# The clip of a quadratic ramp: one pass moved from VectorE to ScalarE, and two comparisons fused

## The chip, the cores and the metric

The kernel runs on one core of a Trainium2 chip. The metric is the device time of one execution in microseconds. The core has a matrix engine (TensorE, PE in the profile, with PEld for its weight loads), VectorE (DVE), ScalarE (ACT), GpSimd (POOL) and a queue that issues DMAs (SyncE, SP). The engines run their own instruction lists in order and meet through semaphores.

## What is computed

A two-step attention over 8 batches of 576 tokens gives x (4608 x 512). A gated layer follows, `(silu(x @ w_gate) * (x @ w_val)) @ w_out`, and then the layer that the change touches:

```python
h = x @ w_in                     # 4608 x 2048
g = where(h >= 1, h, where(h <= -1, 0, (h + 1)**2 / 4))
out = g @ w_out                  # 4608 x 512, fp32
```

The function g, called the ramp here, is 0 below -1, h above 1, and a parabola between.

## The kernel before, in words

The first 765 us are the attention and the gated layer, woven together; the change doesn't touch them. The ramp stage comes after, and makes the rest of the span.

Every fp32 matrix is cut in two parts, a high one (rounded to the type TensorE multiplies fast, a Copy on ScalarE) and a low one (the difference, a subtraction on VectorE or GpSimd), and each product is three matmuls: high by high, low by high, high by low.

The 4608 tokens of the ramp stage are six blocks of 768, each as two halves of 384. The 2048 hidden features are 16 tiles of 128, taken as 8 pairs. For one pair of feature tiles and one block, h consists of four 128 x 384 tiles (the four quarters). They are made by Strassen's scheme with seven products (P1 to P7) of 6 matmuls each in place of eight, so some results are the sum of two PSUM contents. ScalarE copies one of the two to SBUF (`kept`, line 716), VectorE adds the other to it (`total`, line 883). Then each quarter, numbered t, goes through the ramp, with two buffers each of `total` and `clip` in turn (t % 2):

- step `first`: VectorE clips `total` to [-1, 1] into `clip` (line 889), ScalarE makes ((clip + 1)/2) squared in place (line 722, with a bias tile `half`).
- step `second`, issued one quarter later on every engine: VectorE takes the maximum of that and `total` (line 897, into `g3l`), ScalarE cuts the high part `g3h` (line 730), GpSimd the low part `g3l` (line 968).
- step `unit`: TensorE multiplies g's quarter with `w_out`, 9 matmuls of 512 columns, into six PSUM banks that stay for the block.

The order of the steps is written out by the class `Order` (`ramp`, lines 231 to 296, and `passes`, lines 208 to 218) and every engine walks the same list, taking its own part of each step. TensorE's list for a pair q is: P1, unit (q-1,0), P2, P6, unit (q-1,1), P5, P7, unit (q-1,2), P3, unit (q-1,3), P4. In the second pair of a block unit (q-1,0) stands behind P6. P2, P5 and P4 start a PSUM bank anew and so wait for a sum on VectorE: P2 for the fourth quarter of the pair before, P5 for the first quarter, P4 for the third.

Between these steps stand the preparations: the four mixes (VectorE, lines 851 to 857), the high cuts (ScalarE, lines 693 to 699) and the low cuts (GpSimd, lines 953, 959, 963) of the next pair's `w_in`; in the first block also the cuts of `w_out` (ScalarE line 735, VectorE line 903, GpSimd line 974). In the last pair of each block and at the start of the next, seven chunks of the next block's x are cut: `xh` on ScalarE (line 709) and `xl` on VectorE (line 872), where a chunk has 128 x 768 elements. P1 of a pair waits for the first of its weight cuts on GpSimd (L953), P6 for the second (L959). At a block's end ScalarE and VectorE each copy three output banks to SBUF (`o_sb`).

Of the kernel before, what the change touches and what calls it, by code (L numbers as in the profile page):

```python
# [7 lines left out]
ALU = mybir.AluOpType  # L8
ACT = mybir.ActivationFunctionType
AX = mybir.AxisListType  # L10

P = 128
# [29 lines left out]
TT = 384  # L42
# [6 lines left out]
GR = 6  # L49
# [15 lines left out]
class Order:  # L65
# [165 lines left out]
    def ramp(self):  # L231
# [68 lines left out]
        "recip2 a_ready turned2 at_kept built g_hi g_lo a_hi a_lo wo_hi wol_cut gate_val tanh silu y_ready "  # L300
# [3 lines left out]
        "stored_dve stored_act out0 out1 out2 out3").split()  # L304


def program(nc, qT, kT, v, pT, w_gate, w_val, w_out, w2_in, w2_out, out):
    x3_dram = nc.dram_tensor("x3_scratch", (P, KM, TOK), F32, kind="Internal").ap()
    order = Order()
    with ExitStack() as ctx, ExitStack() as gated_mem, ExitStack() as attention_mem:  # L310
# [6 lines left out]
        def right(name, shape, dt=F32, mem=ctx):  # L317
            return mem.enter_context(nc.sbuf_tensor(name, shape, dt, side="right"))
# [49 lines left out]
        o_sb = [right(f"o_sb{n}", [P, BANK]) for n in range(NO)]  # L368
        right("behind_o_sb", [P, 256])
        kept = [right(f"kept{n}", [P, TT]) for n in range(4)]  # L370
        total, clip = ([right(f"{name}{n}", [P, TT]) for n in range(2)] for name in ("total", "clip"))
        x_raw, xl = [[x] for x in right_pair("xl0", [P, 7, 2, TT])]
        xh = right("xh", [P, 7, 2, TT], F32R)
        half = sb("half", [P, 1])
# [234 lines left out]
        def scalar(e):  # L609
            q = Queue(e, sems)  # L610
            for name, *args, j in order.steps:
# [89 lines left out]
                elif name == "cut_x_hi":  # L701
                    b, c = args
                    x = X_OF[PRODUCTS[c]]
                    attention_done(q)
                    q.wait_ge("product", made(NPAIR * b - 1, PRODUCTS[c]))
                    q.wait_ge("x_in", 48 * (b + 1))
                    if x > 2:
                        q.wait_ge("mixed_x", 4 * b + x - 2)
                    e.activation(xh[:, x, :, :], x_raw[b % 2][:, x, :, :], ACT.Copy).then_inc(sems["x_hi"], 1)
                elif name == "keep":  # L710
                    n, c = args
                    product = ("P1", "P6", "P5", "P7")[c]
                    gated_done(q)
                    q.wait_ge("sum", 4 * n - (3, 1, 2, 0)[c])
                    q.wait_ge("product", made(n, product))
                    e.activation(kept[c][:, :], bank[1 if c == 2 else 0][:, 0:TT], ACT.Copy).then_inc(sems["kept"], 1)  # L716
                elif name == "first":
                    n, k = args
                    t = 4 * n + k
                    q.wait_ge("const", 4)  # L720
                    q.wait_ge("clip", t + 1)
                    e.activation(clip[t % 2][:, :], clip[t % 2][:, :], ACT.Square, bias=half[:, :], scale=0.5  # L722
                                 ).then_inc(sems["quad"], 1)
                elif name == "second":
                    n, k = args
                    t = 4 * n + k
                    if t >= GR:
                        q.wait_ge("unit", used(t - GR))
                    q.wait_ge("g", t + 1)
                    e.activation(gh[t % GR][:, :], ramp_raw[t % GR][:, :], ACT.Copy).then_inc(sems["gh"], 1)  # L730
                elif name == "cut_wo3":
                    n, c = args
                    f = pair(n)[c]
                    q.wait_ge(f"wo3_in{n % 4}", 32 * (n // 4 + 1))
                    e.activation(woh3[:, f, :], wo3_raw[:, f, :], ACT.Copy).then_inc(sems["wo3_hi"], 1)
                elif name == "store":
                    b, h = args
                    for n in range(NX3):
                        q.wait_ge(f"x3_{n}", 16 * (B * HALVES // NX3))
                    for c in range(JT):  # L740
                        s = place(b, JT * h + c)
                        if s % 2 == 0:
                            continue
                        q.wait_ge(f"out{s % NO}", 16 * (s // NO))
                        q.wait_ge("unit", used(4 * NPAIR * (b + 1) - 1 - h) - JT + c + 1)
                        e.activation(o_sb[s % NO][:, :], acc2[JT * h + c][:, :], ACT.Copy
                                     ).then_inc(sems["stored_act"], 1)

        def vector(e):
            q = Queue(e, sems)  # L750
            e.memset(v_in[0:D, KT - 1, :], 0.0).then_inc(sems["const"], 1)
            for name, *args, j in order.steps:
# [121 lines left out]
                elif name == "sum":  # L874
# [3 lines left out]
                    if t == 0:  # L878
# [3 lines left out]
                    q.wait_ge("g", t - 1)  # L882
                    e.tensor_tensor(total[t % 2][:, :], bank[0 if k == 1 else 1][:, 0:TT], kept[(0, 2, 1, 3)[k]][:, :],  # L883
                                    ALU.add).then_inc(sems["sum"], 1)
                elif name == "first":
                    n, k = args
                    t = 4 * n + k
                    q.wait_ge("sum", t + 1)
                    e.tensor_scalar(clip[t % 2][:, :], total[t % 2][:, :], -1.0, 1.0, ALU.max, ALU.min  # L889
                                    ).then_inc(sems["clip"], 1)  # L890
                elif name == "second":
                    n, k = args
                    t = 4 * n + k
                    if t >= GR:
                        q.wait_ge("unit", used(t - GR))
                    q.wait_ge("quad", t + 1)
                    e.tensor_tensor(ramp_raw[t % GR][:, :], clip[t % 2][:, :], total[t % 2][:, :], ALU.max  # L897
                                    ).then_inc(sems["g"], 1)
                elif name == "cut_wo3" and args[1]:
                    n, c = args  # L900
                    f = pair(n)[c]
# [190 lines left out]
```

## Time and profile before

| | |
|---|---|
| time, median of 3 runs | 1550.74 us (1549.94 to 1552.88) |
| the profiled execution | 1550.07 us |
| its span, first to last instruction | 1548.3 us |
| granted TensorE clock, mean | 0.994 |
| TensorE busy | 1501.0 us, 97% |
| VectorE busy | 1047.6 us, 68% |
| ScalarE busy | 708.9 us, 46% |
| GpSimd busy | 670.6 us, 43% |

Busy is the time in which the engine has an instruction at work, so an instruction that is held while it waits for a resource counts as busy for all that time; idle is the time ahead of an instruction that waits at a semaphore, and the profile names what released it. The chain of waits follows the last instruction back to what released it, step by step.

### The profile page before, as it was taken

To read this page: it belongs to the slowest core of one execution; us is meant where nothing else is said; L and a number is where in the kernel's file an instruction comes from. 1 tells how busy PE (TensorE), PEld (TensorE's weight loads), DVE (VectorE), ACT (ScalarE), POOL (GpSimd) and SP (SyncE) were. 2 spreads that over 40 slices of the span, in tenths; PEclk is the share of its full clock that TensorE was granted. 3 is DMA by queue.
4 is the path that set the end of the run, shared out by engine and by line. 5 is a ranking of instruction groups with operands and counts; after the bars stand their busy time and mean duration, and the time that the engine had idled before them with its cause. 6 is when DMAs were issued, how large, how long until landed. Compare 5 with 4: busy or idle time off the path is not lost.

```text
span 1548.3 us, 27316 instructions
## 1 busy us (share of the span) xinstructions
PE 1501.0 (97%) x10520; PEld 1344.6 (87%) x10520; DVE 1047.6 (68%) x1935; ACT 708.9 (46%) x1529; POOL 670.6 (43%) x641
## 2 busy tenths in 40 slices
PE   5999999999999999999999989999999999999999
PEld 3899898989899898899888879888988988998987
DVE  3565665756556565657677787786787778778674
ACT  3533333333433333334355655565555455456544
POOL 1532232312213232233266656555655655655554
PEclk8999999999999999999999999999999999999999
DMA  9524343334432432232232130122103013112101
GB/s 323 172 87 145 118 131 102 111 128 134 143 119 87 145 112 87 81 115 96 87 108 55 41 108 29 42 68 77 34 28 123 28 41 107 30 41 69 41 28 41
DMA packets 151489, 141.75 MB, mean 92 GB/s; under 512 B 9536, under 2 KB 138560, under 8 KB 151360
## 3 DMA queue, kind: packets, MB, share of 16 engines
q1 hardware_dynamic: 151360, 140.01, 27.8%
q8 instruction: 84, 1.38, 0.4%
q14 instruction: 45, 0.37, 0.1%
HBM read 121.11 MB, written 18.87 MB: 90 GB/s over the span
## 4 chain that ended last, share of the span: by engine, by line
PE 82%; DVE 9%; ACT 4%; issue 2%; POOL 1%; DMA 1%; SPq 0%; DVEq 0%; ACTq 0%
PE bank L453 75%; PE bank L537 3%; DVE total L883 2%; DVE xl L872 1%; DVE g3l_raw L897 1%; DVE clip L889 1%; ACT g3h L730 1%; DVE wi_lo_raw L857 1%; PE bank L487 1%; PE bank L467 1%; ACT kept L716 1%; DVE g_lo L811 1%; PE bank L476 1%; PE bank L504 1%; ACT clip L722 1%
## 5 line engine op out<-in xcount | busy, mean ns | idle before, releaser
L946 POOL TENSOR_TENSOR yl<-yl_raw,yh 128x288 fp32r<-128x288 f32 x192 | 154.7, 806 | 464.6 <-ACT yh L684 464.6
L968 POOL TENSOR_TENSOR g3l<-g3l_raw,g3h 128x384 fp32r<-128x384 f32 x192 | 206.5, 1076 | 317.5 <-ACT g3h L730 317.5
L453 PE MATMUL bank<-xh,wi_hi 128*128 128x384 f32 x672 | 229.5, 342 | 22.5 <-DVE total L883 16.4
L453 PE MATMUL bank<-yh,woh 128*128 128x288 f32 x768 | 238.6, 311 | 0.0
L679 ACT ACTIVATE yl_raw<-bank 128x288 f32<-128x288 f32 x192 | 78.8, 410 | 339.9 <-PE bank L453 339.9
L453 PE MATMUL bank<-a_hi,g_hi 128*128 128x288 f32 x768 | 229.1, 298 | 0.0
L453 PE MATMUL bank<-xl,wi_hi 128*128 128x384 f32 x672 | 227.0, 338 | 0.0
L453 PE MATMUL bank<-a_hi,g_lo 128*128 128x288 f32 x768 | 226.8, 295 | 0.0
L453 PE MATMUL bank<-a_lo,g_hi 128*128 128x288 f32 x768 | 226.7, 295 | 0.0
L453 PE MATMUL bank<-xh,wi_lo 128*128 128x384 f32 x672 | 226.5, 337 | 0.0
L453 PE MATMUL bank<-wo3h,g3l 128*128 128x512 f32 x576 | 226.5, 393 | 0.0
L453 PE MATMUL bank<-yl,woh 128*128 128x288 f32 x768 | 226.3, 295 | 0.0
L883 DVE TENSOR_TENSOR total<-bank,kept 128x384 f32<-128x384 f32 x192 | 106.1, 553 | 177.3 <-ACT kept L716 134.1
L453 PE MATMUL bank<-yh,wol 128*128 128x288 f32 x768 | 226.0, 294 | 0.0
L453 PE MATMUL bank<-wo3h,g3h 128*128 128x512 f32 x576 | 226.0, 392 | 0.0
L453 PE MATMUL bank<-wo3l,g3h 128*128 128x512 f32 x576 | 225.1, 391 | 0.0
L817 DVE SCALAR_TENSOR_TENSOR yl_raw<-yl_raw,bank 128x288 f32<-128x288 f32 x192 | 86.8, 452 | 181.2 <-ACT yl_raw L679 180.9
L722 ACT ACTIVATE clip<-clip,half 128x384 f32<-128x384 f32 x192 | 118.2, 616 | 199.3 <-DVE clip L889 199.3
L453 PEld LDWEIGHTS bank<-yh,woh 128*128 128x128 f32 x768 | 144.2, 188 | 39.9 <-POOL yl L946 30.2
L453 PEld LDWEIGHTS bank<-xh,wi_hi 128*128 128x128 f32 x672 | 126.5, 188 | 40.8 <-issue 23.7
L897 DVE TENSOR_TENSOR g3l_raw<-clip,total 128x384 f32<-128x384 f32 x192 | 159.0, 828 | 0.3 <-ACT clip L722 0.3
L453 PEld LDWEIGHTS bank<-a_hi,g_hi 128*128 128x128 f32 x768 | 144.8, 188 | 13.2 <-DVE yl_raw L817 12.7
(87 smaller groups left out, 2990.8 us busy)
## 6 DMA issues: line engine op xcount, KB each, us to landing
w_raw<-w_gate SPq DMA_DIRECT2D x48, 512.0 KB, 3.6
w_raw<-w_val SPq DMA_DIRECT2D x48, 512.0 KB, 4.6
wi_raw<-w_in SPq DMA_DIRECT2D x96, 256.0 KB, 3.2
k_in<-kT SPq DMA_DIRECT2D x16, 576.0 KB, 5.6
q_in<-qT SPq DMA_DIRECT2D x16, 576.0 KB, 7.1
x_scratch<-x SPq DMA_DIRECT2D x16, 576.0 KB, 3.4
out<-o_sb SPq DMA_DIRECT2D x36, 256.0 KB, 2.3
v_in<-v_rows SPq DMA_DIRECT2D x8, 1024.0 KB, 7.3
```

The lines of the kernel that those rows point to most:

```text
L453: done = e.matmul(out, a, b, start=first and c == 0, stop=last and c == n - 1, skip_group_check=again)
L467: done = e.matmul(ps[par][t * M:(t + 1) * M, 0:HALF], p_in[x % 2][rows, t, :], k_in[rows, t, h * HALF:(h + 1) * HALF], start=True, stop=True)
L476: done = e.transpose(ps[:, n * P:(n + 1) * P], w1[par][:, at:at + P], ident[:, :])
L487: done = e.matmul(ps[t * M:(t + 1) * M, par * D:par * D + D], wT[par][:, kt, t * M:(t + 1) * M], v_in[:, kt, head * D:head * D + D], start ...
L537: done = e.matmul(ps[par][t * M:(t + 1) * M, :], pp[x % 2][rows, t, :], w[rows, t, :], start=True, stop=True)
L679: e.activation(y[s % YH][:, :], bank[j % NBANK][:, 0:HALF], ACT.Tanh, scale=0.5).then_inc(sems["tanh"], 1)
L722: e.activation(clip[t % 2][:, :], clip[t % 2][:, :], ACT.Square, bias=half[:, :], scale=0.5).then_inc(sems["quad"], 1)
L817: e.scalar_tensor_tensor(yy[:, :], yy[:, :], 1.0, bank[j % NBANK][:, 0:HALF], ALU.add, ALU.mult).then_inc(sems["silu"], 1)
L883: e.tensor_tensor(total[t % 2][:, :], bank[0 if k == 1 else 1][:, 0:TT], kept[(0, 2, 1, 3)[k]][:, :], ALU.add).then_inc(sems["sum"], 1)
L897: e.tensor_tensor(ramp_raw[t % GR][:, :], clip[t % 2][:, :], total[t % 2][:, :], ALU.max).then_inc(sems["g"], 1)
L946: e.tensor_tensor(yl[s % YH][:, :], y[s % YH][:, :], yh[s % YH][:, :].bitcast(F32), ALU.subtract).then_inc(sems["yl"], 1)
L968: e.tensor_tensor(gl[t % GR][:, :], ramp_raw[t % GR][:, :], gh[t % GR][:, :].bitcast(F32), ALU.subtract).then_inc(sems["gl"], 1)
```

## The change

ScalarE no longer waits for a clip: it reads `total` itself and makes root = Relu(total/2 + 1/2), then squares root in place. VectorE has no step `first` any more, and its step `second` makes, in one instruction, the minimum of the squared root with 1 and then the maximum with `total`. The buffers `clip` are now called `root`, as is their semaphore. ScalarE's Relu waits for `g` of two quarters before, which frees the buffer, and the Square waits for the Relu.

```diff
@@ scalar, step "first"
-                    q.wait_ge("clip", t + 1)
-                    e.activation(clip[t % 2][:, :], clip[t % 2][:, :], ACT.Square, bias=half[:, :], scale=0.5
-                                 ).then_inc(sems["quad"], 1)
+                    q.wait_ge("g", t - 1)
+                    q.wait_ge("sum", t + 1)
+                    e.activation(root[t % 2][:, :], total[t % 2][:, :], ACT.Relu, bias=half[:, :], scale=0.5
+                                 ).then_inc(sems["root"], 1)
+                    q.wait_ge("root", t + 1)
+                    e.activation(root[t % 2][:, :], root[t % 2][:, :], ACT.Square).then_inc(sems["quad"], 1)
@@ vector
-                elif name == "first":
-                    n, k = args
-                    t = 4 * n + k
-                    q.wait_ge("sum", t + 1)
-                    e.tensor_scalar(clip[t % 2][:, :], total[t % 2][:, :], -1.0, 1.0, ALU.max, ALU.min
-                                    ).then_inc(sems["clip"], 1)
                 elif name == "second":
...
                     q.wait_ge("quad", t + 1)
-                    e.tensor_tensor(ramp_raw[t % GR][:, :], clip[t % 2][:, :], total[t % 2][:, :], ALU.max
-                                    ).then_inc(sems["g"], 1)
+                    e.scalar_tensor_tensor(ramp_raw[t % GR][:, :], root[t % 2][:, :], 1.0, total[t % 2][:, :], ALU.min,
+                                           ALU.max).then_inc(sems["g"], 1)
```

## Rows read from the trace of the kernel before

**Rows 1.** The page, part 1: busy us (share of the span) xinstructions.

```profile
PE 1501.0 (97%) x10520; PEld 1344.6 (87%) x10520; DVE 1047.6 (68%) x1935; ACT 708.9 (46%) x1529; POOL 670.6 (43%) x641
```

**Rows 2.** Chain of waits, from 755 us on: start us, us, what.

```profile
913.71 96.27 PE bank L453 x477
...
1042.71 95.84 PE bank L453 x477
```

**Rows 3.** Waits of TensorE, 755 to 1549: us in total, times, longest.

```profile
PE bank L453 <- DVE total L883: 16.4, 13, 1.7
...
PE bank L453 <- POOL wi_lo L959: 2.3, 5, 0.5
```

**Rows 4.** Groups by line, ScalarE then VectorE: xcount | busy us, mean ns | idle before.

```profile
L722 ACT ACTIVATE clip<-clip,half 128x384 f32<-128x384 f32 x192 | 118.2, 616 | 199.3 <-DVE clip L889 199.3
...
L617 ACT ACT_TABLE_LOAD x1 | 1.3, 1283 | 0.7 <-PEq L1087 0.7
...
L838 DVE TENSOR_TENSOR x<-bank,x 128x288 f32<-128x288 f32 x320 | 124.7, 448 | 28.4 <-PE bank L453 27.7
...
L821 DVE SCALAR_TENSOR_TENSOR yl_raw<-yl_raw,bank 128x288 f32<-128x288 f32 x192 | 87.2, 454 | 20.8 <-PE bank L453 0.5 <-DVE yl_raw L817 0.5
```

**Rows 5.** Lines L889 and L897 by themselves: ns min/median/max, first, last.

```profile
L889 DVE TENSOR_SCALAR clip<-total x192: 359/742/1510, 766.8 to 1537.2; 128x384 f32<-128x384 f32 x192
...
L897 DVE TENSOR_TENSOR g3l_raw<-clip,total x192: 543/549/1656, 772.5 to 1538.4; 128x384 f32<-128x384 f32 x192
```

**Rows 6.** Timeline of VectorE in one passage: start us, us, instruction [idle before].

```profile
1016.60 0.56 DVE L883 TENSOR_TENSOR total<-bank,kept 128x384 f32<-128x384 f32 x1 [2.83 <-ACT kept L716]
...
1017.47 0.55 DVE L897 TENSOR_TENSOR g3l_raw<-clip,total 128x384 f32<-128x384 f32 x1
1017.94 2.64 DVE L872 TENSOR_TENSOR xl<-xl_raw,xh 128x768 fp32r<-128x768 f32 x2
1020.50 0.55 DVE L883 TENSOR_TENSOR total<-bank,kept 128x384 f32<-128x384 f32 x1
1021.08 0.85 DVE L889 TENSOR_SCALAR clip<-total 128x384 f32<-128x384 f32 x1
...
1024.88 0.55 DVE L883 TENSOR_TENSOR total<-bank,kept 128x384 f32<-128x384 f32 x1
...
1030.84 0.55 DVE L883 TENSOR_TENSOR total<-bank,kept 128x384 f32<-128x384 f32 x1
```

**Rows 7.** Timeline of ScalarE, the same passage.

```profile
1011.09 0.49 ACT L716 ACTIVATE kept<-bank 128x384 f32<-128x384 f32 x1 [0.96 <-PE bank L453]
1012.46 0.62 ACT L722 ACTIVATE clip<-clip,half 128x384 f32<-128x384 f32 x1 [0.88 <-DVE clip L889]
...
1015.72 0.85 ACT L716 ACTIVATE kept<-bank 128x384 f32<-128x384 f32 x2
1017.59 0.62 ACT L722 ACTIVATE clip<-clip,half 128x384 f32<-128x384 f32 x1 [1.02 <-DVE clip L889]
1018.11 0.53 ACT L730 ACTIVATE g3h<-g3l_raw 128x384 fp32r<-128x384 f32 x1
...
1020.01 1.14 ACT L699 ACTIVATE wi_hi<-wi_lo_raw 128x512 fp32r<-128x512 f32 x2
```

**Rows 8.** Timeline of GpSimd, the same passage.

```profile
1018.72 1.05 POOL L968 TENSOR_TENSOR g3l<-g3l_raw,g3h 128x384 fp32r<-128x384 f32 x1 [3.37 <-ACT g3h L730]
1019.73 1.99 POOL L953 TENSOR_TENSOR wi_lo<-wi_raw,wi_hi 128x512 fp32r<-128x512 f32 x1
...
1041.25 1.41 POOL L959 TENSOR_TENSOR wi_lo<-wi_lo_raw,wi_hi 128x512 fp32r<-128x512 f32 x1
```

**Rows 9.** Timeline of TensorE, the same passage: the matmuls after its three waits.

```profile
1021.20 0.41 PE L453 MATMUL bank<-xh,wi_hi 128*128 128x384 f32 x1 [0.84 <-DVE total L883]
...
1031.54 0.41 PE L453 MATMUL bank<-xh,wi_hi 128*128 128x384 f32 x1 [1.53 <-DVE total L883]
...
1042.71 0.44 PE L453 MATMUL bank<-xh,wi_hi 128*128 128x384 f32 x1 [0.48 <-POOL wi_lo L959]
```

More of the change, by code:

```diff
@@ L370, in program @@
         kept = [right(f"kept{n}", [P, TT]) for n in range(4)]
-        total, clip = ([right(f"{name}{n}", [P, TT]) for n in range(2)] for name in ("total", "clip"))
+        total, root = ([right(f"{name}{n}", [P, TT]) for n in range(2)] for name in ("total", "root"))
         x_raw, xl = [[x] for x in right_pair("xl0", [P, 7, 2, TT])]
```

2 rows, old and new, of the table SEMS are left out of this document.

## The prediction

> **What bounds the kernel now.** I read the page's busy shares first: TensorE works 97% of the span [rows 1]. A change on ScalarE and VectorE can only give back time in which TensorE waits, so I looked for that. The diff touches the ramp stage alone (from 766 us on). The chain of waits shows it as long stretches of TensorE, one per block: 477 matmuls in 95.84 us, 0.2009 us each, while two such stretches start 129.00 us apart (913.71, 1042.71) [rows 2]. A block has 624 matmuls (8 pairs of 78), so 125.4 us of work: some 3.5 us are lost per block, and there are five passages between blocks. The waits of TensorE give the cause: 16.4 us for VectorE's sum `total` (13 times), 2.3 us for GpSimd's weight cut L959 (5 times) [rows 3]. Inside a block TensorE does not wait. The prize is about 17 us, and any time gained on VectorE elsewhere is worth nothing.
>
> In a passage VectorE is the late one. Call the last pair of a block q, its quarters 0 to 3, the next pair q'. VectorE's sums come at 1016.60 (q,1), 1020.50 (q,2), 1024.88 (q,3) and 1030.84 (q',0), with no idle time ahead of the last three [rows 6]; TensorE restarts after the sums at 1021.20 and 1031.54, with 0.84 and 1.53 us of idle time, and at 1042.71 after 0.48 us for GpSimd [rows 9]. The extra work is the cutting of the next block's x (`xl`, some 0.87 us each: two took 2.64 us, 0.97 of it held up, as shown below [rows 6]).
>
> The lengths vary: the clip takes 359 to 1510 ns, the maximum 543 to 1656 ns on the same tile [rows 5]. The timelines show why: the clip of 1021.08 ends at 1021.93, just after GpSimd's L953 (1021.72); the second `xl` of 1017.94 ends at 1020.58, 0.81 us after `g3l` (1019.77); L953, begun at 1019.73, ends 1.14 us after that `xl` [rows 6, 8]. So GpSimd's operations and VectorE's with SBUF operands alone go one at a time, in turn when both wait. The sum, which reads PSUM, isn't held.
>
> **The change, part by part.** (a) 192 clips go. Alone one costs 0.36 us [rows 5], and it has to wait for the sum, so from the start of the sum to that of the maximum it is 0.87 us (1016.60 to 1017.47) [rows 6]. Without it the maximum, which reads the previous quarter's tiles, can follow the sum at the spacing of independent instructions, 0.47 us (1017.47 to 1017.94) [rows 6]. I write 0.48. That is 0.39 us less per quarter if nothing of GpSimd is in the way; where something is, the maximum waits in the clip's place.
>
> (b) The maximum becomes a scalar_tensor_tensor of the same two SBUF tiles. No row has that pair of operands. The nearest are L821, a scalar_tensor_tensor with one PSUM source, 454 ns, and L838, a tensor_tensor of the same shape, 448 ns [rows 4]: the same rate. So I take the maximum's 0.55 us [rows 5]; the lower end is no less than that. The upper end, if the operation ran at half rate, adds 384 elements again: L897's 0.549 us less the 0.15 us or so that doesn't grow (0.448 us at 288 elements, 0.549 at 384 gives 0.10 us per 96) is 0.40 us more.
>
> The Trainium skill speaks against this step: "Vector Engine (DVE) Microarchitecture Reference", section "Points that are easy to get wrong", says that this kind of instruction with two SBUF sources that aren't bf16 halves its throughput. No run so far shows it; by it the sum below loses 0.4 us at each maximum, and that is the first rival.
>
> (c) ScalarE gets 192 Relus of 128x384 with a bias tile, as the Square has now: 0.616 us [rows 4]. The Square then waits for the Relu's end: from Relu to Square it is no less than the 0.52 us of two instructions that don't wait for each other (1017.59 to 1018.11) and no more than its length and the 0.09 us of a hand-over to another engine (`g3h` ends at 1018.64, GpSimd starts at 1018.72), 0.71 [rows 7, 8]; I take 0.65, nearer to the second, since the Square does wait. Square to `g3h` stays 0.52. ScalarE is idle much of each pair: 118 us of squares for 192 units, and 199.3 us of idle time ahead of them [rows 4], so 192 x 0.65 = 125 us fits in the waits for the clip that go. No function table is a cost I expect: there is one load (1283 ns) in the whole span, though Copy, Exp, Tanh and Square alternate [rows 4].
>
> The Trainium skill's "ScalarE: Activation LUTs", section "Rules for kernel authors", gives relu, max and min to VectorE. In rows the price is 0.62 us on ScalarE for 0.36 us on VectorE; per element that is a loss, and it pays only because VectorE is the late engine in the passages.
>
> (d) The Relu's added wait for `g` is implied: that maximum stands ahead of the same quarter's sum in VectorE's queue. Behind the waiting Relu stand Square, `g3h`, cuts and `kept`; before, the same ones stood behind the clip's wait.
>
> (e) No DMA is moved, and the gated stage and the tail are untouched; at the tail the last `g3l` gets up to 0.3 us later, and 12 matmuls of an earlier unit lie between (I cost it nothing).
>
> **The sum, worked through one passage** (times as in the trace, 10xx.xx us):
> Quarter (q,0): the Square waited for the clip until 12.46. Now the Relu starts behind `kept` (11.09, on TensorE's time as before) at 11.47, and the Square at 12.12 [rows 7]. What follows on ScalarE moves 0.34 us up, and with it the two `kept` of 15.72 and the sum (q,1): 16.27 for 16.60.
> (q,1): maximum 16.75, `xl` 17.22 and 18.09. ScalarE: Relu 16.87, Square 17.52, `g3h` 18.04, so GpSimd asks at 18.65 (0.61 later, as 1018.11 to 1018.72), while the second `xl` is already at work. Before, GpSimd got in ahead of it (1018.72 against 1018.80) and held it 0.97 us. The sum (q,2) comes at 18.96, 1.54 us earlier, and TensorE's first stall is gone.
> (q,2): `g3l` of GpSimd until 19.98, the maximum until 20.39, L953 until 21.53, the third `xl` until 22.34, the fourth until 23.21, the sum (q,3) at 23.13. ScalarE is busy with two `xh` and two `wi_hi` until 20.98, so its Relu is 1.5 us behind the sum, `g3h` at 22.15 and `g3l` at 22.76, held until 24.1.
> (q,3): maximum until 24.51, L959 until 25.65, fifth `xl` until 26.46, `g3l` until 27.33, then the four mixes of the weights with one more L959 of 1.14 us between them; the sum (q',0) at 29.62 for 30.84. That is 1.2 us.
> So most of the 1.54 us stays, but the freed time is taken by GpSimd, whose 7 us of work here (three `g3l` of 1.0, three cuts of 1.3) now fall on VectorE's maxima and `xl` rather than on the clip. The stall ahead of TensorE's restart shrinks from 1031.54 to 1030.3, a gain of 1.2 us per passage.
> Then the cut L959 of the next pair, for which TensorE waits 0.48 us now: its `g3l` follows Relu and Square (1.2 us from the sum's end to `g3h`) on a ScalarE that also stores outputs, and now the maximum gets in between `g3l` and L959. I get its end at 1041.6 for 1042.66 [rows 8]; TensorE restarts at 1041.7 for 1042.71, so of the 1.2 us 1.0 is left.
> Five passages: 5.0 us. The profiled execution took 1550.07 us (span 1548.3, 1.8 around it): 1545.1. The median of the runs is 0.7 above the profiled execution, so 1545 to 1546; I say 1545, as the first block's start also waits for sums and may give 0.5.
>
> **Rivals.**
> 1. The fused maximum runs at half rate (above). Three maxima lie between the sums (q,1) and (q',0): 3 x 0.40 = 1.2 us, the whole gain. Time 1550 (1548.5 to 1552). For it: no row shows the operand pair. Against: L821 equals L838, and L897 with both sources in SBUF costs what one in PSUM does (549 against L883's 0.55).
> 2. The ScalarE-GpSimd line takes over and it gets slower: from the sum's end to `g3h` it is 1.2 us (0.04 + 0.65 + 0.52) where an unblocked clip gave 0.95 (1017.16 to 1018.11) [rows 6, 7], so `g3l` and the cuts L953 and L959 queued behind come 0.25 to 0.65 us later, and TensorE's P1 and P6 wait for those. It decides where the cut's slack is under 0.25 us: the five waits for L959 [rows 3] and the pairs of the first block, where ScalarE also cuts w_out. Price: 5 x 0.65 + 7 x 0.3 = 5.4 us, with no relief if GpSimd's turns eat the VectorE gain: 1555. For it: ScalarE 1.5 us behind in (q,2). Against: inside the passages a later VectorE stall covers it, and where the clip was held (median 0.74 us [rows 5]) the new line is no longer than the old one.
> 3. The order of turns falls better than I worked out and both large stalls go: 0.84 + 1.53 per passage, 5 x 2.4 = 12 us, 1538. For it: 3.5 us per block are there to be had. Against: GpSimd's 7 us fill what is freed.
> 4. Relu needs another table than Square: two loads of 1.28 us per unit, 490 us on ScalarE, some 300 us slower. One load for four functions speaks against it; I give it 1%.
>
> **How the numbers follow.** Forecast (3.1 to 8 us faster) 0.55; rival 1 0.14; rival 2 0.13; rival 3 0.10; rival 4 0.01; a gain of my kind that is smaller (under 3.1 us) 0.07. What a measurement of this kernel can tell from no change is about 0.2%, 3.1 us. Faster, under 1547.6: 0.55 + 0.10 = 0.65. Within: 0.14 + 0.07 = 0.21 (rival 1, the small gain). Slower: 0.13 + 0.01 = 0.14. The range goes from rival 3's 1538 to 1553, short of rival 2's full price; the forecast's own range is 1542 to 1547.5.
>
> **What would show it.** TensorE's waits for `total` fall from 16.4 to about 10 us and those for L959 rise from 2.3 to about 4; the sum after the second `xl` of a passage has lost its 0.97 us. VectorE's busy time falls by clearly less than the 143 us of clips, since maxima are held longer: their median rises over 549 ns while the minimum stays near 543. ScalarE's rises by 118 to 125 us. Wrong if the minimum of the new instruction is near 950 ns (rival 1), if TensorE has many new waits for GpSimd or `kept` (rival 2), if blocks still start 129.0 us apart, or under 126.5.

## The result: 12.9 us faster, where 5 were forecast

| | before | after |
|---|---|---|
| median | 1550.73 us | 1537.79 us |
| lowest to highest, 4 runs each | 1549.94 to 1552.88 | 1537.54 to 1538.94 |
| profiled execution, its span | 1550.07, 1548.3 us | 1537.86, 1536.0 us |
| after / before | | 0.9916 [0.9899, 0.9933] |

The kernel became faster, as forecast, but by 12.9 us instead of 5. The time lies 0.2 us below the range (1538 to 1553). TensorE had the same work in both (1501.0 and 1500.3 us busy), so the 12 us can only be waits. First the page's busy row and TensorE's waits of the kernel after; the columns are those of [rows 1] and [rows 3].

```profile
PE 1500.3 (98%) x10520; PEld 1345.8 (88%) x10520; DVE 888.9 (58%) x1743; ACT 799.6 (52%) x1721; POOL 669.9 (44%) x641
```

```profile
PE bank L453 <- DVE total L886: 7.0, 7, 1.3
PE bank L453 <- ACT kept L716: 2.1, 1, 2.1
PE bank L453 <- POOL wi_lo L956: 1.5, 5, 0.3
PE bank L453 <- issue: 0.6, 1, 0.6
PE bank L453 <- POOL wi_lo L950: 0.2, 1, 0.2
```

Lines have moved: `total` is L886 now, GpSimd's second weight cut L956, the fused maximum L894, Relu L723, Square L726. Waits for `total` fell from 16.4 us in 13 stalls to 7.0 in 7, and those for the second cut, which were to rise, fell from 2.3 to 1.5 us.

The chain of waits (start us, us, what) has one long stretch per block, as in [rows 2]:

```profile
907.96 97.27 PE bank L453 x483
...
1035.34 96.89 PE bank L453 x483
...
1416.69 113.16 PE bank L453 x558
```

These are TensorE's restarts after the second cut in the first, second and fifth passage. Before they were at 913.71, 1042.71 and 1428.93. The two restarts shown are 127.4 us apart for 129.0, over all four later blocks 127.2 for 128.8 in the mean. So TensorE was 5.8 us ahead after the first block, and it gained 6.5 us in the four later ones, 1.62 us in each on average. Nothing was gained behind the fifth passage: the restart there came 12.2 us earlier, and so did the span's end (12.3).

One passage of VectorE (compare [rows 6]): start us, us, instruction, idle before.

```profile
1010.30 0.56 DVE L886 TENSOR_TENSOR total<-bank,kept 128x384 f32<-128x384 f32 x1 [3.54 <-ACT kept L716]
1010.77 0.55 DVE L894 SCALAR_TENSOR_TENSOR g3l_raw<-root,total 128x384 f32<-128x384 f32 x1
1011.24 1.82 DVE L875 TENSOR_TENSOR xl<-xl_raw,xh 128x768 fp32r<-128x768 f32 x2
1012.98 0.55 DVE L886 TENSOR_TENSOR total<-bank,kept 128x384 f32<-128x384 f32 x1
...
1017.12 0.55 DVE L886 TENSOR_TENSOR total<-bank,kept 128x384 f32<-128x384 f32 x1
...
1023.66 0.55 DVE L886 TENSOR_TENSOR total<-bank,kept 128x384 f32<-128x384 f32 x1
```

From sum to sum it is 2.68, 4.14 and 6.54 us. The prediction worked out 2.69, 4.17 and 6.49; before it was 3.90, 4.38 and 5.96. The two `xl` took 1.82 us instead of 2.64, since GpSimd's `g3l` now asks at 1012.56, behind the second one's start. So from sum to sum the working held to 0.05 us. The miss is in what lies around these three distances. Here is ScalarE ahead of and in the passage, then TensorE with its two stalls (three in [rows 9]).

```profile
1005.25 0.49 ACT L716 ACTIVATE kept<-bank 128x384 f32<-128x384 f32 x1 [1.44 <-PE bank L453]
1005.64 0.61 ACT L723 ACTIVATE root<-total,half 128x384 f32<-128x384 f32 x1
1006.28 0.53 ACT L726 ACTIVATE root<-root 128x384 f32<-128x384 f32 x1
1006.71 0.51 ACT L733 ACTIVATE g3h<-g3l_raw 128x384 fp32r<-128x384 f32 x1
```

```profile
1024.35 0.42 PE L453 MATMUL bank<-xh,wi_hi 128*128 128x384 f32 x1 [1.18 <-DVE total L886]
1035.34 0.44 PE L453 MATMUL bank<-xh,wi_hi 128*128 128x384 f32 x1 [0.30 <-POOL wi_lo L956]
```

The Square takes 0.53 us where 0.62 were assumed, and `g3h` follows it after 0.43 instead of 0.52. The stall ahead of the restart is 1.18 us for 1.53; that for the second cut is 0.30 for 0.48. Lastly the two new instructions, the Square by group and the maximum by its line (min/median/max ns):

```profile
L726 ACT ACTIVATE root<-root 128x384 f32<-128x384 f32 x192 | 101.0, 526 | 6.1
```

```profile
L894 DVE SCALAR_TENSOR_TENSOR g3l_raw<-root,total x192: 542/669/1358, 772.4 to 1526.3; 128x384 f32<-128x384 f32 x192
```

What the prediction didn't look at is the first passage, around 900 us. The timeline of TensorE there, first of the kernel before, then of the kernel after:

```profile
886.06 0.44 PE L453 MATMUL bank<-xh,wi_hi 128*128 128x384 f32 x1 [0.75 <-ACT kept L716]
891.01 0.41 PE L453 MATMUL bank<-xh,wi_hi 128*128 128x384 f32 x1 [1.58 <-DVE total L883]
897.08 0.42 PE L453 MATMUL bank<-xh,wi_hi 128*128 128x384 f32 x1 [1.67 <-DVE total L883]
902.54 0.42 PE L453 MATMUL bank<-xh,wi_hi 128*128 128x384 f32 x1 [1.05 <-DVE total L883]
913.71 0.44 PE L453 MATMUL bank<-xh,wi_hi 128*128 128x384 f32 x1 [0.47 <-POOL wi_lo L959]
```

```profile
887.65 0.41 PE L453 MATMUL bank<-xh,wi_hi 128*128 128x384 f32 x1 [0.57 <-issue]
891.28 0.42 PE L453 MATMUL bank<-xh,wi_hi 128*128 128x384 f32 x1 [0.27 <-DVE total L886]
896.97 0.41 PE L453 MATMUL bank<-xh,wi_hi 128*128 128x384 f32 x1 [1.25 <-DVE total L886]
907.96 0.44 PE L453 MATMUL bank<-xh,wi_hi 128*128 128x384 f32 x1 [0.30 <-POOL wi_lo L956]
```

It has 5.5 us of stalls before, against 2.85 (0.84 + 1.53 + 0.48) in [rows 9], and 2.4 after.

Nor did it look at the pairs of the first block ahead of that passage. TensorE's waits of the kernel before have a line for GpSimd's first weight cut that [rows 3] leaves out; in the kernel after, the chain of waits has one stretch through all these pairs:

```profile
PE bank L453 <- POOL wi_lo L953: 0.8, 4, 0.3
```

```profile
776.85 99.91 PE bank L453 x495
```

The kernel before has four restarts there, at 825.24, 841.35, 857.46 and 873.60, where a pair's P1 waits for that cut, with 0.10 to 0.28 us of idle time. A restart costs more than its idle time: matmuls of 0.34 us otherwise start 0.17 us apart, and this overlap is lost.

### The profile page after: what moved, and what is told of

Read it like the earlier page. It is cut to its first block, busy times and chain, and to the rows that moved or that the text cites. A ratio compares the mean times of both kernels' runs of the same rounds, so it can differ in the third digit from the quotient of the medians.

```text
span 1536.0 us, 27175 instructions
## 1 busy us (share of the span) xinstructions
PE 1500.3 (98%) x10520; PEld 1345.8 (88%) x10520; DVE 888.9 (58%) x1743; ACT 799.6 (52%) x1721; POOL 669.9 (44%) x641
## 4 chain that ended last, share of the span: by engine, by line
PE 89%; ACT 4%; DVE 4%; POOL 1%; issue 1%; DMA 1%; SPq 0%; DVEq 0%; ACTq 0%
PE bank L453 81%; PE bank L537 3%; ACT xh L709 1%; DVE xl L875 1%; PE bank L467 1%; PE bank L504 1%; PE bank L487 1%; DVE g_lo L814 1%; PE bank L476 1%; ACT root L723 1%; PE bank L525 1%; ACT g3h L733 1%; PE bank L514 1%; DVE total L886 1%; POOL wi_lo L956 1%
## 5 line engine op out<-in xcount | busy, mean ns | idle before, releaser
L886 DVE TENSOR_TENSOR total<-bank,kept 128x384 f32<-128x384 f32 x192 | 106.7, 556 | 321.1 <-ACT kept L716 184.3
L453 PE MATMUL bank<-xh,wi_hi 128*128 128x384 f32 x672 | 228.9, 341 | 11.6 <-DVE total L886 7.0
L716 ACT ACTIVATE kept<-bank 128x384 f32<-128x384 f32 x192 | 92.8, 489 | 200.7 <-PE bank L453 200.6
L894 DVE SCALAR_TENSOR_TENSOR g3l_raw<-root,total 128x384 f32<-128x384 f32 x192 | 166.4, 867 | 0.8 <-ACT root L726 0.8
```

The source lines that it names most:

```text
L453: done = e.matmul(out, a, b, start=first and c == 0, stop=last and c == n - 1, skip_group_check=again)
L894: e.scalar_tensor_tensor(ramp_raw[t % GR][:, :], root[t % 2][:, :], 1.0, total[t % 2][:, :], ALU.min, ALU.max).then_inc(sems["g"], 1)
```

## The experiments

The theory from the result: VectorE's list in the passages is late, each clip that goes shortens it, and the excess over the forecast is the first block and the shorter Square. The rivals are told with each group. All ratios are to runs of the kernel before on the same chip, and a gain is the ratio's; medians of two kernels in different rows may come from different chips, where the kernel before itself has 1550.2 to 1551.4.

The five columns on the right are from the profiled executions. The clock is TensorE's granted clock from 770 to 790 us, as a share of full speed. Then comes TensorE's time between four of its matmuls in the ramp stage: from the first to the 77th (the start), from there to the 567th, the last ahead of the first passage's stalls (the pairs), from there to the 679th, where TensorE restarts after the second cut (the first passage), and from there to the same matmul in the fifth passage (four later). In the kernel before these matmuls start at 763.86, 785.07, 884.92, 913.71 and 1428.93 us, in the kernel after at 764.08, 784.66, 882.54, 907.96 and 1416.69.

| kernel | median us | ratio to before | clock | start | pairs | first passage | four later |
|---|---|---|---|---|---|---|---|
| before | 1550.73 | | 0.91 | 21.21 | 99.85 | 28.79 | 515.22 |
| after | 1537.79 | 0.9916 [0.9899, 0.9933] | 0.83 | 20.58 | 97.88 | 25.42 | 508.73 |
| e1, after + unread clip | 1550.62 | 0.9998 [0.9989, 1.0008] | 1.00 | 20.35 | 99.78 | 29.04 | 515.37 |
| e2, after + unread clip of 183 columns | 1544.78 | 0.9962 [0.9952, 0.9973] | 0.91 | 21.59 | 97.88 | 28.09 | 512.18 |
| e11, after + unread reduction | 1547.33 | 0.9974 [0.9961, 0.9986] | 1.00 | 20.02 | 98.19 | 27.47 | 515.18 |
| e3, before, no clip, no Relu | 1532.94 | 0.9892 [0.9878, 0.9907] | 1.00 | 19.75 | 97.88 | 25.29 | 505.33 |
| e4, after + unread activation | 1547.50 | 0.9983 [0.9974, 0.9992] | 0.83 | 23.34 | 97.88 | 26.77 | 514.92 |
| e5, after, Square with a bias tile | 1541.40 | 0.9938 [0.9925, 0.9950] | 0.91 | 21.74 | 97.88 | 25.81 | 510.25 |
| e6, new ramp in block 0 only | 1545.43 | 0.9964 [0.9952, 0.9976] | 0.83 | 21.82 | 97.88 | 25.61 | 515.27 |
| e7, new ramp behind block 0 only | 1544.66 | 0.9961 [0.9946, 0.9976] | 0.83 | 23.50 | 99.86 | 28.64 | 508.75 |
| e8, new ramp in the passages' pairs only | 1544.34 | 0.9958 [0.9944, 0.9973] | 0.83 | 21.21 | 99.84 | 26.85 | 509.84 |
| e14, new ramp in the first 8 quarters only | 1549.13 | 0.9993 [0.9984, 1.0001] | 0.91 | 21.31 | 99.35 | 28.80 | 515.22 |
| e12, before, one late w_out cut shortened | 1549.49 | 0.9993 [0.9983, 1.0002] | 1.00 | 20.69 | 99.84 | 28.29 | 515.31 |
| e13, before, no w_out cuts in the last pair | 1548.98 | 0.9985 [0.9975, 0.9994] | 1.00 | 20.93 | 100.44 | 27.10 | 515.35 |
| e9, after, mixes later | 1533.42 | 0.9888 [0.9872, 0.9905] | 0.91 | 21.46 | 97.88 | 24.32 | 504.34 |
| e10, e9 + second cut earlier | 1529.62 | 0.9862 [0.9847, 0.9877] | 0.83 | 22.90 | 97.88 | 23.53 | 501.16 |
| e15, before + e10's order | 1547.65 | 0.9983 [0.9974, 0.9992] | 0.83 | 21.18 | 99.81 | 28.38 | 512.96 |

The start varies from execution to execution: e7 has the old ramp there, as the kernel before, and took 2.3 us more. The granted clock is a cause that the profile shows, first before, then e7, behind the start's stalls (stretch, its length, TensorE's busy us and instructions, granted clock, DMA share and GB/s):

```profile
780.00:784.00 4.00, 4.00 (x22) 1.00 0.00 0
```

```profile
780.00:784.00 4.00, 4.00 (x13) 0.50 0.00 0
```

At half of the full clock (the lower level, 1.2 GHz for 2.4) TensorE got through 13 matmuls in 4 us, for 22. So a difference of 2 us in the start proves nothing by itself: kernels with the old ramp there have 20.69 to 23.50, those with the new one and nothing added 20.58 to 22.90. The other columns repeat where two kernels are the same: the pairs to 0.1 us, the first passage to 0.2, the four later blocks to 0.15.

### The clip's length, or its being held?

e1 puts the clip back as an instruction whose result nobody reads, with everything else as after. If the gain is VectorE's length, it goes.

```diff
+                elif name == "first":
+                    n, k = args
+                    t = 4 * n + k
+                    q.wait_ge("sum", t + 1)
+                    e.tensor_scalar(junk[:, :], total[t % 2][:, :], -1.0, 1.0, ALU.max, ALU.min)
```

> The changed kernel with the clip put back on VectorE, into a tile that nobody reads, so that ScalarE doesn't wait for it. Theory (VectorE's list, shorter by the clip in the stretches where it is late, gives all of the gain): the time goes back to 1548 to 1552 us. Rival (the gain comes from ScalarE, which no longer waits for a clip that GpSimd holds up): 1538 to 1541 us.

Measured: the whole gain goes (0.9998), in the pairs, the first passage and the later blocks alike (in its first passage the clock was lowered for a while, 0.85 from 890 to 900 us). So the gain comes with taking that instruction off VectorE; the fused maximum, the Relu and the shorter Square together neither give nor cost anything that can be told. e2 makes it shorter, `junk[:, 0:183]`, with the aim that it wouldn't be held by GpSimd.

> The same, but the unread instruction takes 183 of the 384 columns, an odd number, so that (an estimate from the clip's 359 ns for 384 columns and the 448 to 549 ns of one element at a time) it lasts 0.34 us and may not have to take turns with GpSimd. Theory (VectorE's own time decides): as with the full clip, 1547 to 1552. Rival (taking turns with GpSimd decides, the clip was one more instruction that can be held): the new instruction shows a constant length and the time is 1538 to 1543.

The two lines by themselves, e1 then e2 (min/median/max ns):

```profile
L893 DVE TENSOR_SCALAR junk<-total x192: 359/380/1289, 766.8 to 1536.6; 128x384 f32<-128x384 f32 x192
```

```profile
L893 DVE TENSOR_SCALAR junk<-total x192: 254/376/976, 767.6 to 1532.6; 128x183 f32<-128x183 f32 x192
```

e2's was still held (up to 976 ns) and shorter too (254 ns). Half of the gain came back, 1544.78 us, between the two expectations, which either cause explains: inconclusive. e11 separates them: a reduction reads one tile, `e.tensor_reduce(junk[:, 0:1], total[t % 2][:, 0:203], AX.X, ALU.max)`, with 203 columns so that it lasts as long as an unheld clip.

> The changed kernel with an unread tensor_reduce of 203 columns in the clip's place on VectorE, by an estimate from the kernel's own reduce (745 ns for 576 columns, 1.04 ns each) 0.36 us as the clip alone. Question: does the clip cost by its length or because GpSimd holds it and it holds GpSimd? Theory A (taking turns matters): the reduce shows one constant length and the time is 1541 to 1546, well under the unread clip's 1550.6. Theory B (its length alone): 1549 to 1551.

```profile
L893 DVE TENSOR_REDUCE junk<-total x192: 364/365/367, 765.8 to 1532.0; 128x1 f32<-128x203 f32 x192
```

It is never held: 364 to 367 ns in all 192 cases. The time, 1547.33 us, lies between the two expectations, and each holds for a part. The four later blocks are back at 515.18, all their gain gone. The first block keeps 1.7 of the 2.0 us of its pairs and 1.3 of the 3.4 of its passage, where e1 kept none. So in the later passages the clip's 0.36 us alone is the price, held or not; being held counted in the first block only. (One of six runs, 4505.63 us, was left out; why it was so long isn't known.)

### Where in the stage?

e6 and e7 choose the ramp by quarter, `new(t)` being `t < 32` and `t >= 32` (a block has 32 quarters), the rest as before.

> The new ramp in the first block alone (quarters 0 to 31), the old one in the rest. Theory (the start and the first block, where w_out is cut as well, gave 4.1 us, the first passage included in part): 1544.5 to 1547. Rival (they only look so in the trace, the gain is handed on and lost later): 1549 to 1551.

> The old ramp in the first block, the new one from quarter 32 on. Theory: the complement of the run before, four passages at 1.6 us and the second half of the first: 1541.5 to 1544.5, and both gains add up to 12.9 us within 1. Rival (the two are not independent): a sum under 10 us.

The ratios are gains of 5.6 and 6.0 us, 11.6 together. That is 1.3 under the 12.9, a little more than the 1 us expected, but each of the three has an interval of some 2 us or more to either side. e6 has the pairs and the passage of the kernel after and the later blocks of the kernel before, e7 the other way round. The first block, one of six, gives nearly half. e8 has `new(t)` for the last pair of a block and the first of the next, `t // 4 % NPAIR in (NPAIR - 1, 0) and t >= 4`.

> The new ramp only in the last pair of each block and the first of the next (40 pairs keep the old one, and with it 160 clips). Theory (a clip costs only where VectorE is late, in the passages): the four later blocks gain their 6.5 us as with the whole change, the first one its passage's 3 us, not the start: 1540 to 1543 us. Rival (the gain is spread over all pairs): in proportion, 20% of 12.9, so 1547.5 or more.

These are 11 of the 48 pairs (148 clips stay, not the 160 of the expectation). It gains 6.5 us, far from the rival's 1547.5 but less than expected (1544.34 us for 1540 to 1543). Of the later blocks' 6.5 us it has 5.4 (515.22 to 509.84), of the first passage's 3.4 it has 1.9, and of the first block's pairs nothing. So the passages are the place in the later blocks, though a part of the gain there, and nearly half of it in the first, hangs on clips outside these two pairs; how, was not traced. e14 takes the first 8 quarters of the stage, `t < 8`.

> The new ramp for the first two pairs (8 of 192 quarters) alone. Theory (the stage's start gives 1.5 to 2 us by itself): 1548 to 1549 where the kernel before has 1550.2 to 1551.4. Rival (the start's gain in the trace is the spread from one execution to the next): no difference that can be told.

1.1 us by the ratio [-0.2, 2.5]: not clearly distinguishable from nothing. In the trace 0.5 us of it is in the pairs (99.35), and the start's 21.31 is the kernel before's 21.21. e12 and e13 ask why the first passage's stalls were larger. Only block 0 cuts `w_out`. e12 takes VectorE's last cut down to 8 of 512 columns and multiplies that tile's high part in place of its low one; e13 drops all four cuts of the last pair, on three engines, and its units take the tiles of the pair before (one of the edits is shown). Both are on the kernel before, and both give another output.

```diff
-                elif name == "cut_wo3":
+                elif name == "cut_wo3" and args[0] < NPAIR - 1:
```

> The kernel before, with VectorE's cut of the last tile of w_out (line 903, 1.76 us in the first passage) shortened to 8 columns, and that tile's low part left out of the products. My sum took the first passage to be like the four later ones (3.5 us lost), the trace showed 5.5. Theory (this cut in VectorE's list makes the difference): 1.5 to 2 us less than the kernel before, 1548.5 to 1549.5, and the first passage stalls like the others. Rival (the longer stalls come from ScalarE's cut of w_out): no difference, 1550 to 1551.5.

> The kernel before without all four cuts of w_out in the last pair of the first block (two on ScalarE, one each on VectorE and GpSimd); that pair's units take the tiles of the pair before, so the output is another. Theory (these cuts make the first passage lose 5.5 in place of 3.5 us): 1.5 to 2.5 us less than the kernel before, its four stalls become two. Rival (the first passage is slow for another reason, the start's waits carried on): under 0.8 us less and the ScalarE wait and the third stall stay.

e12 gives 1.1 us by the ratio [-0.3, 2.6], not the 1.5 to 2 expected; its first passage is 0.5 us shorter and still has its five stalls. In e13 the first passage looks like this on TensorE:

```profile
886.48 0.45 PE L453 MATMUL bank<-xh,wi_hi 128*128 128x384 f32 x1 [0.25 <-ACT kept L716]
891.43 0.41 PE L453 MATMUL bank<-xh,wi_hi 128*128 128x384 f32 x1 [1.59 <-DVE total L883]
901.79 0.41 PE L453 MATMUL bank<-xh,wi_hi 128*128 128x384 f32 x1 [1.54 <-DVE total L883]
912.94 0.44 PE L453 MATMUL bank<-xh,wi_hi 128*128 128x384 f32 x1 [0.47 <-POOL wi_lo L959]
```

The stall of 1.67 us is gone and that for `kept` fell from 0.75 to 0.25 us; one of 1.05 us grew to 1.54. The sum fell from 5.5 to 3.85 us, the passage from 28.79 to 27.10, the time by 2.3 us [0.9, 3.9]; of the stalls four are left, not the two expected, and the pairs ahead took 0.6 us longer (100.44), which was not traced. So the `w_out` cuts are what makes the first passage worse than the others, by 1.7 of the 2.7 us between 5.5 and 2.85; the other 1.0 us (1.59 for 0.84 at the first stall, mainly) was not traced.

### What does the ScalarE side cost?

e3 is the kernel before without its clip and without a Relu: `clip` is made by the Square straight from `total`.

```diff
-                    q.wait_ge("clip", t + 1)
-                    e.activation(clip[t % 2][:, :], clip[t % 2][:, :], ACT.Square, bias=half[:, :], scale=0.5
+                    q.wait_ge("g", t - 1)
+                    q.wait_ge("sum", t + 1)
+                    e.activation(clip[t % 2][:, :], total[t % 2][:, :], ACT.Square, bias=half[:, :], scale=0.5
```

> The kernel before without its clip: ScalarE squares (h+1)/2 of the whole sum, with neither clip nor Relu, and VectorE takes the plain maximum, so that g is wrong below -1 and above 1. It gives VectorE's gain without ScalarE's price. Theory: ScalarE's Relu is hidden nearly everywhere, so 1534 to 1537 against the changed kernel's 1537.8. Rival (the Relu costs what I feared, the line from sum to GpSimd's cuts): 1530 or less.

1532.94 us, under the 1534 to 1537 expected and above the rival's 1530: 4.9 us under after by the medians, but 3.7 by the ratios (0.9892 and 0.9916), which is within the expectation; in the trace 3.4 us lie in the four later blocks. That is what the Relu costs less what e3 pays for its Square, which still has the bias tile; the Relu's own price is the larger by that, as e5 will show. Without the clip g is wrong below -1 and above 1. e4 adds an unread activation of 352 columns (0.58 us) between Relu and Square.

> The changed kernel with one more ScalarE activation per quarter (352 columns, unread, between Relu and Square, some 0.5 us each, 96 us in all). Theory: ScalarE has room and the rest is hidden except at the stage's start and in the passages: 1538 to 1542. Rival (the line from ScalarE through GpSimd's cuts takes over): 1545 to 1550.

It costs 9.7 us, more than the theory allowed; the rival, that ScalarE has little room left, was right. 7.5 us of it lie in the five passages (1.35 in the first, 6.2 in the later ones), nothing in the pairs; the rest may be the start, which is 2.8 us longer and varies by as much. TensorE's waits in e4:

```profile
PE bank L454 <- DVE total L888: 8.7, 7, 1.7
PE bank L454 <- POOL wi_lo L958: 4.7, 5, 1.1
```

Those for the second cut rise from 1.5 to 4.7 us: the line from sum over Relu, Square, `g3h` and `g3l` to the cut. e5 gives the Square a bias tile of zeros (`bias=half[:, 1:2]`), so that it lasts what the prediction assumed.

> The changed kernel with a bias tile of zeros for the Square, so that it lasts 0.616 us as I had assumed, in place of 0.526. My sum left ScalarE's length out as hidden; the extra activation of 0.52 us per quarter had cost 9.7 us. Theory (ScalarE's line is on the path in the passages and at the start): in proportion, 0.09/0.52 x 9.7 = 1.7 us, so 1539 to 1540. Rival (hidden, as I had it): 1537.5 to 1538.2.

```profile
L726 ACT ACTIVATE root<-root,half 128x384 f32<-128x384 f32 x192 | 118.6, 618 | 6.3
```

0.09 us more in each Square costs 3.6 us by the medians (3.4 by the ratios, which have intervals of some 2 us to either side), twice the 1.7 expected. In the trace it is 0.38 us in each of the four later passages (508.73 to 510.25) and 0.39 in the first, so 1.9 us in all five; the start differs by 1.2 more, which is within what it varies.

### What is left of the stalls

In a passage VectorE makes the four mixes of the following pair's weights ahead of the sum (q',0) that TensorE waits for. e9 issues them behind that sum, in the first pair of the later blocks only. e10 also issues GpSimd's second cut one quarter earlier. e15 has e10's edits on the kernel before.

```diff
-            self.prep(q + 1, 0)
+            late = q and q % NPAIR == 0
+            if not late:
+                self.prep(q + 1, 0)
...
             self.passes(q, 0)
+            if late:
+                self.prep(q + 1, 0)
...
             self.prep(q + 1, 2, 3)
+            if late:              # e10 and e15
+                self.prep(q + 1, 4)
...
-            self.prep(q + 1, 4)
+            if not late:          # e10 and e15
+                self.prep(q + 1, 4)
```

> The changed kernel, and in the first pair of each later block VectorE's four mixes of w_in stand behind the first sum in place of ahead of it. What is left of the stalls in a passage is the restart that waits for this sum (idle 1.18 and 0.17 more). Theory (VectorE's list ahead of that sum is the whole of it): 5 x 1.35 = 6.7 us less, 1530 to 1533. Rival (the cuts on GpSimd that need the mixes get late, or the stall moves on): 1536 or more.

> The same, and GpSimd's second cut of w_in (line 956 of the changed kernel) one quarter earlier in that pair, ahead of the low cut of g that it stands behind. Theory: the restart that waits for it (0.30 and 0.17) goes too, 2.3 us more: 1528 to 1531. Rival (that low cut then comes late for its unit): no better than the run before.

> The kernel before with only the two reorderings of the fastest kernel (mixes behind the sum, second cut a quarter earlier, each in the first pair of a later block), the old ramp. Theory (independent parts: what the reordering takes away is the last restart, 1.53 and 0.48 with 0.17 each, and the first stall of 0.84 stays since it comes from the clip and the turn that GpSimd gets): 5 x 2.3 = 11.7 us less, 1538.5 to 1540. Rival (the reordering needs the shorter list, without it the stall only moves to the next sum): 1543 or more.

e9 takes 4.4 us off the kernel after, not the 6.7 expected; by the columns it is 1.1 in each of the five passages, 5.5 in all. TensorE's waits for the second cut rose from 1.5 to 3.1 us, as its rival had in part. That is what e10 takes away: it gains 1.9 us in each passage against the kernel after. e10 is the fastest, 1529.62 (1529.27 to 1529.70), 8.2 us under after and within what was expected. Its chain from the first passage on, and all of TensorE's waits in the ramp stage:

```profile
892.30 122.34 PE bank L460 x609
1014.65 124.93 PE bank L460 x624
...
1390.39 130.90 PE bank L460 x648
```

```profile
PE bank L460 <- DVE total L893: 2.1, 3, 1.0
PE bank L460 <- ACT kept L723: 1.6, 1, 1.6
PE bank L460 <- POOL wi_lo L957: 1.4, 1, 1.4
PE bank L460 <- issue: 0.6, 1, 0.6
```

A whole block of 624 matmuls is one stretch; blocks start 125.2 us apart ((1390.39 - 1014.65) / 3), the 125.4 us that the prediction gave as pure work. On the kernel before the same edits give only 2.6 us where 11.7 were expected; the rival's 1543 or more was right. TensorE in one passage of e15, then VectorE ahead of the second restart:

```profile
1020.63 0.41 PE L460 MATMUL bank<-xh,wi_hi 128*128 128x384 f32 x1 [0.86 <-DVE total L890]
1040.58 0.44 PE L460 MATMUL bank<-xh,wi_hi 128*128 128x384 f32 x1 [1.54 <-DVE total L890]
```

```profile
1036.40 1.50 DVE L896 TENSOR_SCALAR clip<-total 128x384 f32<-128x384 f32 x1
1037.82 1.64 DVE L904 TENSOR_TENSOR g3l_raw<-clip,total 128x384 f32<-128x384 f32 x1
```

The restart of 1031.54 [rows 9] no longer waits, but TensorE has a stall as long some nine microseconds on, for a later sum, (q',3). Ahead of that sum VectorE's clip took 1.50 and its maximum 1.64 us, both held. So the order pays in full only once the clips are off the list.

## Why the forecast was right in sign and wrong in size

By the profiled executions the gain is 12.2 us, 5.0 forecast. The mechanism named, fewer clips on VectorE's late list in the passages, is right; the sum failed where it went through the first block unread and in the length of the Square. Step by step:

- **The clip off VectorE (a): right.** The distances between the sums came out to 0.05 us; e1 and e11 show that this length is the cause of the later blocks' gain.
- **The fused maximum (b): right.** Its shortest is 542 ns, as the tensor_tensor's 543 [rows 5]. Rival 1, and the Trainium skill's rule ("Vector Engine (DVE) Microarchitecture Reference", section "Points that are easy to get wrong") that this operand pair halves the throughput, are not borne out: that would be near 950 ns.
- **The Square (c): failed.** "Square to `g3h` stays 0.52" was the spacing of the old Square, 0.616 us with a bias tile, although the diff drops the bias tile. The new one measured 0.526, and the spacing 0.43. `g3h`, an activation of the same shape without one, was in the trace before at 0.51 to 0.53 [rows 7]. The Trainium skill says the same in "ScalarE: Activation LUTs", section "What ACT_TABLE_LOAD costs": each pointer operand adds about 93 ns; 618 - 526 = 92 here agrees. By e5 this is 0.38 us per passage, 1.9 us in five: a quarter of the miss. By its medians, 3.6 us, it would be half; the difference isn't placed.
- **"125 us fits in the waits" (c): wrong.** ScalarE's idle share was read over the whole stage, but in the passages its line is nearly as late as VectorE's: 0.58 us more cost 7.5 us in the passages (e4), 0.09 us cost 1.9 there (e5), and the Relu costs 3.7 or more (e3). The sum through the passage did carry these delays, so the forecast was not hurt by it, but the sentence is false.
- **The wait for the second cut, 1.0 of 1.2 us left: mis-sized.** Some 0.2 us of gain per passage was to be lost there. With the long Square (e5) the distance from the `total` stall to the second cut's restart is 11.26 us for 11.17 before, a loss of 0.09; after it is 10.99. Waits were to rise to 4 us and fell to 1.5.
- **"Five passages: 5.0 us": failed for the first.** It was taken to be like the others, unread. Its stalls were 5.5 us, not 2.85, and 3.1 of them went, not 1.0; from the 567th matmul to the restart TensorE gained 3.4 us. e13 shows ScalarE's, GpSimd's and VectorE's cuts of `w_out` as the larger part of the difference, and e11 that there the held clips counted.
- **"Inside a block TensorE does not wait": failed for the first.** The pairs ahead of the first passage took 99.85 us before and 97.88 after, in every kernel with the new ramp there and no more on VectorE. The prediction had these 2.0 us at nothing, although the waits for L953 stood in the same view as [rows 3]. Here too the held clips counted: with the unheld reduction (e11) 1.7 of the 2.0 us stay, with the clip (e1) none. It is the four restarts behind the first weight cut that went: each cost 0.37 to 0.55 us, 1.8 of the 2.0 together.
- **The start, "may give 0.5": open.** TensorE's waits from 771 to 780 us fell from 4.6 to 3.1, but the granted clock was lower too, 0.79 for 0.89 from 764 to 780 us, and a TensorE that takes longer over its matmuls waits less without being earlier. In e15, with the old ramp and a clock of 0.83 from 770 to 790 us, the waits at the start were 3.6 us. It reached its 77th matmul 0.6 us sooner, which is less than the start varies, and e14 shows no gain there.

So the 7.2 us missed lie in the four later passages (2.5: 1.5 Square, 1.0 the rest, mostly the second cut), in the first passage (2.4), in the first block's pairs (2.0) and in the start (0.6, not told from its variation; the 0.5 was not in the sum), less 0.2 by which the ramp stage began later.

Rival 2 (the ScalarE and GpSimd line takes over) didn't happen: TensorE's waits for `kept` fell from 2.8 to 2.1 us, those for the cuts from 3.1 to 1.7. Rival 3 named nearly the right time, 1538, by another way, and that is luck: it had both stalls of each passage gone, where the one of 1.53 us is still 1.18, and nothing gained outside the passages. To take that stall away needs e9. Rival 4: the Relu needed no table load.

ScalarE's busy time was to rise by 118 to 125 us. It rose by 90.7, as the shorter Squares take 101.0 us for 118.2 and neighbours overlap. VectorE's was to fall by clearly less than the clips' 142.7 us. It fell by 158.7. The fused maximum is held more often, as said (median 669 ns for 549, in all 166.4 us for 159.0), but the last of the four mixes, which stood where GpSimd's turn came, fell from 55.8 to 29.1 us.

## What to carry to other kernels

Read the stalls of every passage, the first too, before multiplying one by five; the first block had work that the others don't. Write down the operands of each new instruction and take its length from a row with the same ones: 0.09 us in each Square cost 0.38 us in each passage, since it stood in a line that ended last. When an engine's in-order list is late in one stretch, an instruction less there and work issued a little later do more together than apart: 12.9 us for the first, 2.6 for the second, 21 for both. And before two traces are compared in a stretch with stalls, read the granted clock there: here the start of the stage took 2.3 us longer with the same ramp in an execution where the clock was lowered for longer.

## What the runs showed of the hardware

- VectorE's tensor_scalar from SBUF to SBUF is held by GpSimd even at an odd width (183 columns: 254 ns at the least, 976 at the most), a tensor_reduce from the same tile never (364 to 367 ns).
- A Square of 128x384 takes 526 ns with constants and 618 ns with a bias tile. Between two that depend on each other through a semaphore, start to start, it is 0.64 us for a Relu of 0.61, only 0.03 more than its length.
- e10's four runs lie within 0.43 us, the kernel before's four within 2.9. That a program whose engines aren't late repeats better is a guess; no run tests it.
- TensorE's granted clock differed between executions in the same few microseconds of the same work: 1.00 before and 0.50 in e7 from 780 to 784 us, 22 matmuls for 13.
